# Key blocks 5 to 8 of an attention kernel as unsplit fp32 products

**Profile.** The page is one execution under the profiler, slowest core; times in us unless marked ns, Lnnn a source line. Parts: engine busy times, 40 slices in busy tenths (PEclk is TensorE's granted clock), DMA queues, the critical chain, the costliest instruction groups (busy, mean ns, idle before and its releaser), DMA issues.

```text
span 675.6 us, 12136 instructions
## 1 busy us (share of the span) xinstructions
PE 644.4 (95%) x4656; PEld 614.8 (91%) x4656; DVE 495.9 (73%) x966; ACT 359.1 (53%) x627; POOL 278.1 (41%) x227
## 2 busy tenths in 40 slices
PE   2799999999999998999999999999899999999997
PEld 2698988988898888899999999999899999999996
DVE  3798998998898983783343346446988888888886
ACT  3687887878797785431211122334654454445443
POOL 3878878787887557990000004765300000000000
PEclk9999999999999999999999999999999999999999
DMA  8656574535645003450000001332000010001001
GB/s 244 199 159 143 140 177 115 167 91 157 135 139 133 1 1 125 162 182 32 0 1 1 1 0 64 125 125 93 1 1 1 0 48 1 2 0 48 1 1 47
DMA packets 17626, 51.77 MB, mean 77 GB/s; under 512 B 2208, under 2 KB 3744, under 8 KB 17568
## 3 DMA queue, kind: packets, MB, share of 16 engines
q1 hardware_dynamic: 17568, 51.00, 26.3%
HBM read 32.11 MB, written 2.36 MB: 51 GB/s over the span
## 4 chain that ended last, share of the span: by engine, by line
PE 84%; DVE 6%; DMA 4%; POOL 2%; ACT 1%; issue 1%; SPq 1%; ACTq 0%; DVEq 0%
PE ps L775 28%; PE ps L802 28%; PE ps L720 12%; PE ps L748 11%; PE ps L733 5%; DVE prob L566 3%; DMA q_st<-q_raw 2%; DMA q_raw<-in_q_dram 1%; DMA w_raw<-in_w_dram 1%; SPq L253 1%; DVE numer L634 1%; POOL w_st L367 0%; POOL q_raw L322 0%; POOL prob L353 0%; DVE pT_lo L571 0%
## 5 line engine op out<-in xcount | busy, mean ns | idle before, releaser
L802 PE MATMUL ps<-g_hi,w_st 128*128 128x384 f32 x768 | 211.3, 335 | 7.4 <-DVE x_lo L662 2.8
L775 PE MATMUL ps<-x_hi,w_st 128*128 128x384 f32 x768 | 212.8, 338 | 0.0
L802 PEld LDWEIGHTS ps<-g_hi,w_st 128*128 128x128 f32 x768 | 140.2, 188 | 9.3 <-DVE g_lo L623 3.2
L367 POOL TENSOR_TENSOR w_st<-w_raw,w_st 128x512 fp32r<-128x512 f32 x64 | 89.7, 1430 | 135.9 <-ACT w_st L455 135.9
L775 PEld LDWEIGHTS ps<-x_hi,w_st 128*128 128x128 f32 x768 | 140.5, 188 | 0.0
L775 PE MATMUL ps<-x_lo,w_st 128*128 128x384 f32 x384 | 129.9, 338 | 0.0
L802 PE MATMUL ps<-g_lo,w_st 128*128 128x384 f32 x384 | 128.6, 335 | 0.0
L720 PE MATMUL ps<-k_st,q_st 128*128 128x384 f32 x480 | 101.4, 350 | 18.5 <-DVE q_st L551 9.5
L566 DVE TENSOR_SCALAR_CACHE_REDUCE prob<-ps 128x1152 f32<-128x1152 f32 x72 | 97.6, 1356 | 23.1 <-PE ps L720 22.3
L353 POOL TENSOR_SCALAR prob<-prob,recip 128x1152 f32<-128x1152 f32 x72 | 88.8, 1233 | 53.1 <-DVE recip L582 52.7
L571 DVE TENSOR_TENSOR pT_lo<-ps,pT_hi 128x640 fp32r<-128x640 f32 (+1 forms) x144 | 106.3, 750 | 2.6 <-ACT pT_hi L433 2.0
(11 more groups left out here) (54 smaller groups left out, 698.1 us busy)
## 6 DMA issues: line engine op xcount, KB each, us to landing
w_raw<-in_w_dram SPq DMA_DIRECT2D x32, 512.0 KB, 3.2
q_st<-q_raw SPq DMA_DIRECT2D x28, 288.0 KB, 4.4
v_raw<-in_v_dram SPq DMA_DIRECT2D x16, 288.0 KB, 4.8
q_raw<-in_q_dram SPq DMA_DIRECT2D x7, 576.0 KB, 4.6
k_raw<-in_k_dram SPq DMA_DIRECT2D x7, 576.0 KB, 6.3
k_st<-k_hi SPq DMA_DIRECT2D x14, 288.0 KB, 3.2
k_st<-k_raw SPq DMA_DIRECT2D x14, 288.0 KB, 3.9
out_dram<-y_out SPq DMA_DIRECT2D x12, 192.0 KB, 2.2
```

The source lines that it names most:

```text
L367: pool.tensor_tensor(w_slot(1, u % NF, c.start, c.stop), w_raw[:, u % NR, c], w_slot(0, u % NF, c.start, c.stop).bitcast(F32), ALU.subtract)\
L775: last = pe.matmul(up_bank(u), w_slot(a, ft, kt * P, kt * P + P), (x_hi, x_lo)[b][:, kt, tokens(bk)], start=(kt == 0 and n == 0), stop=(kt ...
L802: last = pe.matmul(down_bank(dt), w_slot(a, ft, DM + dt * P, DM + dt * P + P), (g_hi, g_lo)[b][:, u % NG, :], start=(ft == 0 and n == 0), ...
```

**Starting point.**

| what | value |
|---|---|
| time, median of 3 runs | 680.97 us (680.58 to 681.58) |
| the profiled execution's own time | 677.4 us |
| span of the profiled execution | 675.6 us |
| granted TensorE clock, share of full speed | 1.0 |
| TensorE matmul busy (share of the span) | 644.4 us (95%) |
| VectorE busy | 495.9 us (73%) |
| ScalarE busy | 359.1 us (53%) |
| GpSimd busy | 278.1 us (41%) |

**Computes.**

```python
q_pool = q.reshape(B, H, S // 2, 2, D).mean(axis=3)
scores = 1 / sqrt(D) * q_pool @ k.T
attn = exp(scores - max(scores))
attn = attn / (sum(attn) + 1e-09)
x = attn @ v                     # heads side by side: 1152 tokens x 512
h = x @ w_in;  x = max(0.01 * h, h) @ w_out
h = x @ w_in2; return (h * tanh(log1p(exp(h)))) @ w_out2
```

**Modification.** Key blocks 5 to 8 (the second fill of every tile) are no longer split. ScalarE copies that fill as plain fp32 into a new tile `pT_raw`, VectorE does nothing on it, and the values of these four blocks come from DRAM by a DMA of their own into `v_end`, as plain fp32 with 64 columns. A group has 14 matmuls instead of 18: ten fp32r as before for blocks 0 to 4, and four fp32 by fp32 for blocks 5 to 8, written to the lower 64 rows of bank 7 only. The addition of 1e-9 goes from VectorE to GpSimd, and the rings `prob`, `negmax`, `rowsum`, `recip` have six slots instead of four.

```diff
-    NS, NT = 4, 6
+    NS, NT = 6, 6
+        v_end = sb(attn, "v_end", [P, 4, 4, D])
-        pT_hi = sb(attn, "pT_hi", [P, KT, NT * P], F32R)
-        pT_lo = sb(attn, "pT_lo", [P, KT, NT * P], F32R)
+        pT_hi = sb(attn, "pT_hi", [P, 5, NT * P], F32R)
+        pT_lo = sb(attn, "pT_lo", [P, 5, NT * P], F32R)
+        pT_raw = sb(attn, "pT_raw", [P, 4, NT * P])
...
-        VALUES = {6: (0, 0, 9, 0), 7: (0, 9, 18, 0), 8: (1, 0, 10, 0), 0: (1, 10, 18, 1), 1: (2, 0, 9, 1),
-                  2: (2, 9, 18, 1), 3: (3, 0, 8, 1), 4: (3, 8, 10, 1), 5: (3, 10, 18, 1)}
+        VALUES = {6: (0, 0, 7, 0), 7: (0, 7, 14, 0), 8: (1, 0, 7, 0), 0: (1, 7, 14, 1), 1: (2, 0, 7, 1),
+                  2: (2, 7, 14, 1), 3: (3, 0, 6, 1), 4: (3, 6, 8, 1), 5: (3, 8, 14, 1)}
...
+            def load_v_end(head):
+                if head >= 4:
+                    sp.wait_ge(pv_done, 2 * (head - 4) + 2)
+                sp.dma_start(v_end[:, head % 4, :, :], v[head, :, KT - 4:KT, :]).then_inc(v_end_in[head % 4], 16)
...
+            def guard_sum(tile):
+                s = slice(tile % NS, tile % NS + 1)
+                pool.wait_ge(exp_done, tile + 1)
+                pool.tensor_scalar(rowsum[:, s], rowsum[:, s], 1.0, 1e-9, ALU.mult, ALU.add).then_inc(sum_guarded, 1)
...
                     normalise(step - 2)
+                if 0 <= step - 1 < TILES:
+                    guard_sum(step - 1)
...
-                act.copy(fill_at(pT_hi, fill), fill_from(fill)).then_inc(hi_done, 1)
+                act.copy(raw_at(fill) if is_raw(fill) else fill_at(pT_hi, fill), fill_from(fill)).then_inc(hi_done, 1)
...
-                for fill in fills[:1]:
-                    lo_of_fill(fill)
-                if 0 <= step - 1 < TILES:
-                    guard_sum(step - 1)
-                for fill in fills[1:2]:
-                    lo_of_fill(fill)
+                for fill in fills:
+                    if not is_raw(fill):
+                        lo_of_fill(fill)
                 if 0 <= step - 1 < TILES:
                     reciprocal(step - 1)
...
+                products = [(kt, part) for kt in range(5) for part in range(2)]
+                products[8:8] = [(kt, None) for kt in range(5, KT)]
                 for i in range(a, b):
-                    kt, part = divmod(i, 2)
-                    last = pe.matmul(ps[:, 7, 0:width], v_cat[:, head % 4, kt, :, :].rearrange("p a d -> p (a d)"),
-                                     (pT_hi, pT_lo)[part][:, kt, col:col + width], start=(i == 0), stop=(i == 2 * KT - 1))
+                    kt, part = products[i]
+                    first, final = i == 0, i == len(products) - 1
+                    if part is None:
+                        last = pe.matmul(ps[0:D, 7, 0:width], v_end[:, head % 4, kt - 5, :], pT_raw[:, kt - 5, col:col + width],
+                                         start=first, stop=final)
+                    else:
+                        last = pe.matmul(ps[:, 7, 0:width], v_cat[:, head % 4, kt, :, :].rearrange("p a d -> p (a d)"),
+                                         (pT_hi, pT_lo)[part][:, kt, col:col + width], start=first, stop=final)
```

More of the change, by code:

```diff
@@ L102, in attention_two_mlps @@
         k_in, q_in, v_in = sem("k_in"), sem("q_in"), [sem("v_in0"), sem("v_in1")]
+        v_end_in = [sem(f"v_end_in{j}") for j in range(4)]
         k_twice = [sem(f"k_twice{j}") for j in range(4)]
@@ L131, in fills_at, with is_raw, splits @@
             return [2 * tile, 2 * tile + 1]
+        def is_raw(fill):
+            return fill % 2 == 1
+        def splits(fill):
+            return sum(not is_raw(f) for f in range(fill + 1))
         def keys_of(fill):
@@ L141, in fill_at, with raw_at @@
             return pT[:, first:first + n, c:c + P].rearrange("p t (h n) -> p h t n", h=2)
+        def raw_at(fill):
+            c = fill // 2 % NT * P
+            return pT_raw[:, :, c:c + P].rearrange("p t (h n) -> p h t n", h=2)
         def fill_banks(fill):
@@ L160, in groups_over, with products_of @@
             return 4 * pair + [1, 1, 1, 2, 3, 3, 4, 4, 4][t]
-        VALUES = {6: (0, 0, 9, 0), 7: (0, 9, 18, 0), 8: (1, 0, 10, 0), 0: (1, 10, 18, 1), 1: (2, 0, 9, 1),
-                  2: (2, 9, 18, 1), 3: (3, 0, 8, 1), 4: (3, 8, 10, 1), 5: (3, 10, 18, 1)}
+        def products_of(g):
+            return 14
+        VALUES = {6: (0, 0, 7, 0), 7: (0, 7, 14, 0), 8: (1, 0, 7, 0), 0: (1, 7, 14, 1), 1: (2, 0, 7, 1),
+                  2: (2, 7, 14, 1), 3: (3, 0, 6, 1), 4: (3, 6, 8, 1), 5: (3, 8, 14, 1)}
         def values_at(step):
@@ L178, in group_ended @@
             made = values_at(step) if step >= 0 else None
-            return made[0] if made and made[2] == 2 * KT else None
+            return made[0] if made and made[2] == products_of(made[0]) else None
         STEPS = TILES + 6
@@ L260, in _ @@
             load_v(2)
+            for head in range(3):
+                load_v_end(head)
             for u in range(NR):
@@ L266, in _ @@
                     load_v(2 * n + 3)
+                if n >= 1:
+                    load_v_end(2 * n + 1)
+                if n + 1 < NPAIR:
                     move_k(n + 1, 1)
                     move_q(n + 1)
+                    if n >= 1:
+                        load_v_end(2 * n + 2)
                 if n + 2 < NPAIR:
@@ L572, in lo_of_fill @@
                                   ALU.subtract).then_inc(lo_done, 1)
[L574 to L577, removed]
             def reciprocal(tile):
@@ L727, in transpose @@
                 pe.wait_ge(norm_done, tile + 1)
-                if fill >= 2:
-                    pe.wait_ge(lo_done, fill - 1)
+                if fill >= 2 and is_raw(fill - 2):
+                    pe.wait_ge(hi_done, fill - 1)
+                elif fill >= 2:
+                    pe.wait_ge(lo_done, splits(fill - 2))
                 for i in range(n):
@@ L740, in values @@
                 if a == 0:
-                    last_tile = PT * pair + (2, 4, 5, 8)[g % 4]
+                    last_fill = 2 * (PT * pair + (2, 4, 5, 8)[g % 4]) + 1
                     pe.wait_ge(v_split, 2 * head + 2)
-                    pe.wait_ge(lo_done, 2 * last_tile + 2)
+                    pe.wait_ge(lo_done, splits(last_fill))
+                    pe.wait_ge(hi_done, last_fill + 1)
+                    pe.wait_ge(v_end_in[head % 4], 16 * (head // 4 + 1))
                     if g:
                         pe.wait_ge(x_added, g)
+                products = [(kt, part) for kt in range(5) for part in range(2)]
+                products[8:8] = [(kt, None) for kt in range(5, KT)]
                 for i in range(a, b):
-                    kt, part = divmod(i, 2)
-                    last = pe.matmul(ps[:, 7, 0:width], v_cat[:, head % 4, kt, :, :].rearrange("p a d -> p (a d)"),
-                                     (pT_hi, pT_lo)[part][:, kt, col:col + width], start=(i == 0), stop=(i == 2 * KT - 1))
-                if b == 2 * KT:
+                    kt, part = products[i]
[6 more added lines that the diff above has]
+                                         (pT_hi, pT_lo)[part][:, kt, col:col + width], start=first, stop=final)
+                if b == len(products):
                     last.then_inc(pv_done, 1)
@@ L760, in up @@
                 if u == 3:
-                    pe.wait_ge(lo_done, FILLS)
+                    pe.wait_ge(lo_done, splits(FILLS - 1))
                 if u == NF:
```

**Predicted.** The prediction took attention to be bound by TensorE. It summed 681 + 31 (fp32 products) - 3 (relieved VectorE) to about 709 us and predicted 708 us, with a range of 696 to 719.

**Effect.** Change in run time: +4.7%.

The changed kernel takes 713.26 us (median of 4 runs, 711.99 to 714.47) against 681.22 us (680.58 to 681.58) before: slower by 4.7%, ratio 1.047 with a 95% interval of 1.0451 to 1.0489. The profiled execution's own time is 713.91 us, its span 711.7 us.

What follows compares the result with a forecast made beforehand.

Steps and rivals of the forecast that it cites:

- Attention is bound by TensorE, so the products' price counts in full: In attention TensorE runs almost without a gap, 3.50 us for a step with 384-wide values, so the values' cost there counts.
- An fp32 product makes four passes, 0.65 to 0.70 us at width 384 and 0.33 to 0.44 us at 192.: On TensorE, one 64-column fp32 matmul makes four half products one after another; the two matmuls it replaces cost 0.35 or 0.22 us.
- +26 to +37 us for 64 blocks of each width.: Added TensorE time for the values products: 64 x (0.30 to 0.35) + 64 x (0.11 to 0.22) us.
- The relieved VectorE gives back 2 to 4 us.: VectorE loses a 0.68 us subtraction a step; TensorE's scores waited for it only 1.3 us in 220; 2 to 4 us back.
- The extra load and the addition on GpSimd are small.: The addition on GpSimd lies three steps ahead of its use and the extra load is small; no time was given for either.

**Why the prediction was right.**

**The main cause is the time of the fp32 products on TensorE.** With two fp32r products in place of each fp32 product, dealt out over the steps as before, and nothing else altered, the changed kernel takes 680.48 us instead of 713.26, against 680.38 us of the kernel before in the same session. That kernel still has the changed kernel's copies, extra load, addition on GpSimd, six slots and relief of VectorE, so none of these is the loss.

- *Attention is bound by TensorE, so the products' price counts in full.* Right. In attention TensorE is busy for 39.8 of 40 us, and a pair of heads grew from 29.32 to 33.79 us.
- *An fp32 product makes four passes, 0.65 to 0.70 us at width 384 and 0.33 to 0.44 us at 192.* Right in time: 0.68 and 0.36 us. One fp32r product of the same 64 columns took 0.173 and 0.090 us, so the factor is 3.9 and 4.0. The Trainium skill, page "FP8 and Floating Point Precision", section "TensorE Precision Notes", gives four passes for true FP32. The trace agrees: 4 x 0.173 = 0.69 against 0.68 us. It shows the passes by their time alone, since the profile records each fp32 product as two matmuls. That the price is the same because the other 64 columns stay unfilled was argued and not tried.
- *+26 to +37 us for 64 blocks of each width.* Right, with a term missing. At the measured prices the products alone give 64 x (0.68 - 0.35) + 64 x (0.36 - 0.22) = +30 us. Left out were the changes of type. From start to start, the two fp32r products behind an fp32 run take 0.46 instead of 0.34 us at width 384 and 0.31 instead of 0.22 at 192, once for each of four groups a pair; the fp32r product ahead of the run takes 0.37 instead of 0.28 us at 384 and 0.29 instead of 0.19 at 192, in three of the four. That is about 0.7 us a pair, 5 to 6 us in all. Both together are 8 x 0.33 + 8 x 0.14 + 0.7 = 4.5 us a pair, and 4.47 was measured.
- *The relieved VectorE gives back 2 to 4 us.* Not shown to. The row maximum of the scores held TensorE up for 1.3 us in the stretch before and 1.5 us after, while the engine itself came to wait 34.2 us for the scores. What vanished was the scores' wait for the queries' DMA, 1.2 us. All parts of the change other than the fp32 products together moved the time by nothing (680.48 against 680.38 us): in that kernel's trace six pairs took 176.5 us against 177.5 before, and the seventh tile's scores started 0.8 us later. The addition on GpSimd alone cost 3.3 us (683.65 us), in part by delaying the queries' move, so relief and addition may cancel there; the relief was not run alone.
- *The extra load and the addition on GpSimd are small.* Right for the changed kernel: with the addition back on VectorE it took 713.3 us, the same. The prediction had the addition three steps ahead of its use; in the program the reciprocal waits for it in the same step, and the transposes come two steps later. That its cost is covered by TensorE's longer pairs is argued, not shown.

The forecast of 708 us is 5 us under the median, about the size of the missing term, but that close a fit is partly luck. As an estimate from the traces, eight pairs cost 8 x 4.47 = 35.8 us, the start of the pipeline lost 1.8 us, and a lower granted clock in the second MLP 1.5 us. What came back was 1.6 us, from another wait than the forecast's: from the start of the second pair's tile of twelve score matmuls (53.62 us) to that of the eighth (231.11 us) the kernel before needed 177.49 us, 1.6 us more than six undisturbed pairs of 29.32, because the queries came late in two of them; the changed kernel needed 202.79 us, six equal pairs of 33.80. Together this is 37 to 38 us; the spans differ by 36 us (711.7 against 675.6) and the medians by 32 us. The profiled execution of the kernel before (677.4 us) was faster than all its other runs, and no trace shows where those spent the difference.

**What to carry to other kernels.**

Where TensorE sets the steps, price a product by its passes: one fp32 product of 64 weight columns took as long as four fp32r products, so splitting into halves, with both halves of the weights side by side in 128 columns, did the same multiplication in half the time. Saving an engine's work is worth only what the bounding engine waited for that engine, which is read from the idle time before its instructions; here that was 1.3 us of 220. And keep runs of one operand type long: each change between fp32r and fp32 cost about 0.1 us, 0.2 us for a run with fp32r products on both sides.

**What the runs showed of the hardware.**

In the trace the weights behind an fp32 run are not loaded ahead. The weight load row of the first fp32r product behind it, in the timeline of the changed kernel, 108 to 128 us:

```profile
108.79 0.19 PEld L789 LDWEIGHTS ps<-pT_hi,v_cat 128*128 128x128 f32 x1 [0.60 <-issue]
...
108.89 0.19 PEld L789 LDWEIGHTS ps<-pT_lo,v_cat 128*128 128x128 f32 x1
```

The load starts at 108.79 us, as its product does. Its engine had been idle for 0.60 us, and the next product starts 0.28 us later instead of 0.174. With fp32r products in place of the fp32 run the same load starts 0.17 us ahead of its product (179.29 and 179.46 us). Behind the 64x64 transposes, too, a load starts with its product (121.64 us for both in the kernel before).

An fp32r product at width 192 starts every 0.111 us with 128 weight columns and every 0.090 us with 64, while at width 384 both take 0.173 or 0.174: only the narrow product is slower with more weight columns.

Single executions of one kernel differ by several us (the kernel before took 677.62 to 682.59 us in 19 runs). One source is visible in the changed kernel's second MLP (stretch, then busy us of each engine, granted clock, DMA share and GB/s):

```profile
505.00:510.00 5.00, 3.16 (x19) 2.83 (x17) 4.86 (x7) 2.58 (x5) 2.37 (x3) 1.00 0.00 0
510.00:515.00 5.00, 4.00 (x16) 4.03 (x17) 4.90 (x11) 3.84 (x9) 2.42 (x2) 0.74 0.00 0
515.00:520.00 5.00, 5.00 (x28) 5.00 (x28) 3.29 (x7) 2.40 (x5) 2.54 (x2) 0.92 0.00 0
```

TensorE waited 2.84 us at the change of layers until 511.0 us; then the granted clock was 0.74 and 0.92, in part at 1.2 instead of 2.4 GHz, and the first two rows of twelve products took 2.99 us each. The kernel before waited as long at the same change of layers (2.83 us), kept a granted clock of 1.00, and took 2.34 and 2.12 us. These 1.5 us are part of why the two profiled spans stand 36 us apart and the medians 32.
